# Turning queries, keys and output tiles by VectorE in 32x32 blocks, with three accumulator banks

**Trace summary.** How to read it: one execution, slowest core, us unless ns; L and a number is a source line. 1 busy time by engine, 2 the same in 40 slices (tenths; PEclk the granted TensorE clock), 3 DMA queues, 4 the chain that set the end, 5 groups by cost and what they waited for, 6 DMA issues and landing times.

```text
span 768.5 us, 9511 instructions
## 1 busy us (share of the span) xinstructions
PE 727.9 (95%) x3546; PEld 640.9 (83%) x3546; DVE 519.6 (68%) x716; ACT 355.4 (46%) x478; POOL 267.7 (35%) x163
## 2 busy tenths in 40 slices
PE   6989897987999989999999998999999999999997
PEld 5545587876899978999999997999999998999996
DVE  3779887979867687888956476879875466554000
ACT  5979564646465526445635434554744541110000
POOL 2213175554676642333433341424343250000000
PEclk8999999989999999999999999999999999999999
DMA  5332456666487676556645437656654526667542
GB/s 121 91 93 49 96 202 203 204 210 223 121 265 248 256 236 209 159 171 221 190 144 183 153 104 197 191 181 195 201 173 156 168 85 211 224 213 274 206 178 72
DMA packets 118237, 135.88 MB, mean 177 GB/s; under 512 B 69328, under 2 KB 94352, under 8 KB 112048
## 3 DMA queue, kind: packets, MB, share of 16 engines
q1 hardware_dynamic: 117232, 131.16, 52.9%
q0 software_dynamic: 960, 4.13, 1.9%
HBM read 104.60 MB, written 30.67 MB: 176 GB/s over the span
## 4 chain that ended last, share of the span: by engine, by line
PE 83%; DVE 8%; DMA 5%; SPq 2%; issue 1%; ACT 1%; POOL 1%; DVEq 0%
PE acc_ps L365 19%; PE acc_ps L366 19%; PE acc_ps L367 19%; PE s_ps L324 5%; PE s_ps L325 4%; PE o_ps L338 4%; DMA qk_nat<-in_k 4%; PE o_ps L353 3%; PE o_ps L354 3%; PE o_ps L355 3%; DVE g_hi L653 3%; PE qk_ps L313 2%; PE yt_ps L403 1%; DVE g_lo L655 1%; SPq L223 1%
## 5 line engine op out<-in xcount | busy, mean ns | idle before, releaser
L754 POOL TENSOR_TENSOR prob_lo<-prob,prob_hi 112x896 fp32r<-112x896 f32 x72 | 158.7, 2204 | 132.8 <-DVE prob_hi L590 132.8
L365 PE MATMUL acc_ps<-x_hi,w_hl 128*128 128x448 f32 x384 | 144.8, 377 | 14.9 <-DVE g_lo L655 12.3
L366 PE MATMUL acc_ps<-x_lo,w_hl 128*128 128x448 f32 x384 | 143.3, 373 | 0.0
L367 PE MATMUL acc_ps<-x_hi,w_hl 128*128 128x448 f32 x384 | 143.1, 373 | 0.0
L365 PE MATMUL acc_ps<-g_hi,w_hl 128*128 128x448 f32 x384 | 141.3, 368 | 0.0
L366 PE MATMUL acc_ps<-g_lo,w_hl 128*128 128x448 f32 x384 | 140.7, 366 | 0.0
L367 PE MATMUL acc_ps<-g_hi,w_hl 128*128 128x448 f32 x384 | 140.6, 366 | 0.0
L479 ACT ACTIVATE prob<-s_ps,tanh_scale 112x896 f32<-112x896 f32 x84 | 84.7, 1009 | 67.1 <-PE s_ps L325 65.8
L508 ACT ACTIVATE e_sb<-acc_ps 128x448 f32<-128x448 f32 x64 | 34.8, 544 | 151.7 <-PE acc_ps L367 151.7
L365 PEld LDWEIGHTS acc_ps<-x_hi,w_hl 128*128 128x128 f32 x384 | 74.4, 194 | 23.9 <-POOL w_hl L760 10.1
L482 ACT ACTIVATE prob<-prob,cap_sb 112x896 f32<-112x896 f32 x84 | 87.8, 1045 | 2.7
(11 more groups left out here) (56 smaller groups left out, 1056.6 us busy)
## 6 DMA issues: line engine op xcount, KB each, us to landing
w_hl<-w_split SPq DMA_DIRECT2D x48, 768.0 KB, 4.8
w_hl<-w_split SPq DMA_DIRECT2D x36, 1024.0 KB, 4.9
w_split<-w_hl SPq DMA_DIRECT2D x16, 768.0 KB, 5.5
w_split<-w_hl SPq DMA_DIRECT2D x12, 1024.0 KB, 6.6
w_raw<-in_moe_w_in SPq DMA_DIRECT2D x16, 384.0 KB, 3.8
w_raw<-in_moe_w_out SPq DMA_DIRECT2D x12, 512.0 KB, 4.4
qk_nat<-in_q SPq DMA_DIRECT2D x48, 112.0 KB, 4.9
qk_nat<-in_k SPq DMA_DIRECT2D x48, 112.0 KB, 4.9
```

The lines of the kernel that those rows point to most:

```text
L365: nc.tensor.matmul(acc[:, 0:S], wh, rows_hi(a), start=first and a == 0, stop=False)
L366: nc.tensor.matmul(acc[:, 0:S], wh, rows_lo(a), start=False, stop=False)
L367: last = nc.tensor.matmul(acc[:, 0:S], wl, rows_hi(a), start=False, stop=final and a == blocks - 1)
L754: nc.gpsimd.tensor_tensor(prob_lo[u][:, :, :], prob[u][:, :, :], prob_hi[u][:, :, :].bitcast(F32), ALU.subtract).then_inc(prob_lo_ready, 1)
```

**Starting point.**

| what | before |
|---|---|
| time, median of 3 runs | 767.24 us (766.69 to 769.8) |
| profiled execution: its time, its span | 770.32 us, 768.5 us |
| busy of the span: PE, VectorE, ScalarE, GpSimd | 727.9, 519.6, 355.4, 267.7 us |
| mean granted PE clock | 0.977 |
| 0 to 95 us (batch 0, nothing fed): PE, VectorE, ScalarE busy | 81.97, 68.63, 70.01 us |
| 100 to 190 us (first fed batch, its first-layer tiles): PE, VectorE busy | 77.73, 78.62 us of 90 |
| 275 to 455 us (second fed batch): PE, VectorE busy | 177.33, 131.27 us of 180 |
| 455 to 635 us (third fed batch): PE, VectorE busy | 176.86, 130.15 us of 180 |
| DMA packets, moved | 118237, 135.88 MB; 69328 packets under 512 B |
| queue of SyncE's transfers, share of 16 engines' span | 52.9% |

**Computes.**

```python
# q, k, v: (4, 12, 448, 64); cap: scalar; w_in: (768, 2048); w_out: (2048, 768); all f32
def _attn_ref(q, k, v, cap):
    scale = 1.0 / np.sqrt(q.shape[-1])
    scores = scale * np.matmul(q, k.transpose(0, 1, 3, 2))
    scores = cap * np.tanh(scores / cap)
    scores = scores - np.max(scores, axis=-1, keepdims=True)
    attn = np.exp(scores)
    attn = attn / (np.sum(attn, axis=-1, keepdims=True) + 1e-09)
    return np.matmul(attn, v).astype(np.float32)

def _moe_ref(x, w_in, w_out):
    h = x @ w_in
    g = np.where(h > 0.0, h, np.exp(np.minimum(h, 0.0)) - 1.0)
    return (g @ w_out).astype(np.float32)

# x = attention output, (4, 448, 12, 64) -> (1792, 768); result = _moe_ref(x, w_in, w_out)
```

**Patch.** VectorE turns queries and keys in 32x32 blocks: a head arrives as 14 blocks of 32 tokens with the 64 dimensions of q and of k in four groups of 32 lanes, so that one transpose instruction over 128 partitions gives the turned tile in SBUF. Three heads are loaded ahead, across batches. An output tile is turned by VectorE straight from its accumulator into `y_rows`, and stored in blocks of 32 columns by SyncE, four transfers for a tile, two batches later (at the end for the last). `qk_ps` and `yt_ps` are gone; there are three accumulator banks, and a first-layer tile waits for `g_sum_ready`, the last read of its bank, not for `g_ready`. Lanes 0 to 63 of `q_los`, which meet the low parts of the keys, are zero and written once: low times low is left out, and one of three subtractions of a head is gone. Values are loaded in another order of tokens. The diff, without the declarations of semaphores:

```diff
@@ -47,6 +47,12 @@
 PAIRS = H // 2
 HALF = KF // 2
 CHUNKS = KF + 2 * CO
+HEADS = B * H
+SQ = 32
+NG = S // SQ
+NI = P // SQ
+QKB = 3
+ACCS = 3
 RAW = 2
 RING = 4
 LEAD = 3
@@ -58,8 +64,8 @@
     [[[("h", 0)], [("h", 1)], [("h", 2)]]]
     + [[[("h", t)], [("h", t + 1)], [("h", t + 2)]] for t in (3, 6, 9, 12)]
     + [[[], [("h", 15)], []]]
-    + [[[("y", c, 0)], [("yt", c - 1)] if c else [], [("y", c, 1)]] for c in range(CO - 1)]
-    + [[[], [("yt", CO - 2)], [("y", CO - 1, 0), ("flush",), ("y", CO - 1, 1), ("yt", CO - 1)]]]
+    + [[[("y", c, 0)], [], [("y", c, 1)]] for c in range(CO - 1)]
+    + [[[], [], [("y", CO - 1, 0), ("flush",), ("y", CO - 1, 1)]]]
 )
 PLAIN_GAPS = [[[], [], []]] * (H - 1) + [[[], [], [("flush",)]]]
 
@@ -87,12 +93,12 @@
 
 
 def attention_feed_forward(nc, q, k, v, cap, w_in, w_out, out):
-    q_t = q.rearrange("b h (p c) d -> b h p c d", c=NT)
-    k_t = k.rearrange("b h (p c) d -> b h p c d", c=NT)
-    v_t = v.rearrange("b h (p c) d -> b h p c d", c=NT)
+    q_t = q.rearrange("b h (g t) (j e) -> b h j t g e", t=SQ, e=SQ)
+    k_t = k.rearrange("b h (g t) (j e) -> b h j t g e", t=SQ, e=SQ)
+    v_t = v.rearrange("b h (c p) d -> b h p c d", c=NT)
     w_in_t = w_in.rearrange("(kc p) f -> p kc f", p=P)
     w_out_t = w_out.rearrange("(kf p) c -> p kf c", p=P)
-    out_t = out.rearrange("(b p c) m -> b p c m", b=B, c=NT)
+    out_t = out.rearrange("(b g t) (c i e) -> b i t g c e", b=B, t=SQ, i=NI, e=SQ)
     w_split = nc.dram_tensor("w_split", [CHUNKS, P, 2, HALF * P], F32, kind="Internal").ap()
 
     ctx = ExitStack()
@@ -111,7 +117,8 @@
         tanh_scale = sb("tanh_scale", [P, 1])
         ident = sb("ident", [P, P])
 
-        qk_nat = [sb(f"qk_nat{i}", [T, NT, 2, D]) for i in range(2)]
+        qk_blk = [sb(f"qk_blk{i}", [P, NG, SQ]) for i in range(QKB)]
+        qk_turn = [sb(f"qk_turn{i}", [P, NG, SQ]) for i in range(2)]
         v_nat = [sb(f"v_nat{i}", [T, NT, P]) for i in range(2)]
         k_stack = [sb(f"k_stack{i}", [P, S], F32R) for i in range(2)]
         q_his = [sb(f"q_his{i}", [P, S], F32R) for i in range(2)]
@@ -133,14 +140,11 @@
         e_sb = [sb(f"e_sb{i}", [P, S]) for i in range(2)]
         g_hi = sb("g_hi", [P, KF, S], F32R)
         g_lo = sb("g_lo", [P, KF, S], F32R)
-        y_cols = [sb(f"y_cols{i}", [P, S]) for i in range(2)]
-        y_rows = sb("y_rows", [T, NT, DM])
-
-        qk_ps = pb("qk_ps", [P, 512])
+        y_rows = sb("y_rows", [P, NG, CO, SQ])
+
         s_ps = pb("s_ps", [P, 2, 512])
         o_ps = [pb(f"o_ps{i}", [P, 512]) for i in range(2)]
-        acc_ps = [pb(f"acc_ps{i}", [P, 512]) for i in range(2)]
-        yt_ps = pb("yt_ps", [P, 512])
+        acc_ps = [pb(f"acc_ps{i}", [P, 512]) for i in range(ACCS)]
 
         cap_loaded = sem("cap_loaded")
         cap_inverse = sem("cap_inverse")
@@ -201,7 +204,22 @@
 
         def prob_of(s, u, feed):
 
-            return prob[u] if feed or s % 2 == 0 else y_rows[:, 2 * u:2 * u + 2, 0:S]
+            if feed or s % 2 == 0:
+                return prob[u]
+            spare = y_rows.rearrange("p g c e -> p (g c e)")[0:T, 2 * u * S:2 * (u + 1) * S]
+            return spare.rearrange("p (j n) -> p j n", j=2)
+
+        def acc_h(t):
+
+            return acc_ps[t % ACCS]
+
+        def acc_y(c):
+
+            return acc_ps[(KF + c) % ACCS]
+
+        def turned(n):
+
+            return qk_turn[n % 2].rearrange("p g t -> p (g t)")
 
         def v_cols(i):
 
@@ -216,11 +234,13 @@
         def _(sp):
             sp.dma_start(cap_sb[:, :], cap[None, :].broadcast_to([P, 1])).then_inc(cap_loaded, 16)
 
-            def load_qk(b, s):
-                i, n = s % 2, b * H + s
-                wait(sp, qk_transposed, n - 1)
+            def load_qk(n):
+                b, s, i = n // H, n % H, n % QKB
+                wait(sp, qk_turned, n - QKB + 1)
                 for a, src in enumerate((q_t, k_t)):
-                    sp.dma_start(qk_nat[i][:, :, a, :], src[b, s]).then_inc(qk_loaded[i], 16)
+                    for j in range(2):
+                        lanes = slice((2 * a + j) * SQ, (2 * a + j + 1) * SQ)
+                        sp.dma_start(qk_blk[i][lanes, :, :], src[b, s, j]).then_inc(qk_loaded[i], 16)
 
             def load_v(b, s, feed):
                 i, n = s % 2, b * H + s
@@ -257,11 +277,17 @@
                 sp.dma_start(w_hl[w % RING][:, :, w_cols(w)].bitcast(F32),
                              w_split[w, :, :, w_cols(w)]).then_inc(w_back[w % RING], 16)
 
+            def store_tile(m, c, signal):
+                sp.wait_ge(y_rows_ready, m * CO + c + 1)
+                for i in range(NI):
+                    sp.dma_start(out_t[m, i][:, :, c], y_rows[i * SQ:(i + 1) * SQ, :, c]).then_inc(signal, 16)
+
             def one_batch(b, attention, feed):
 
                 if attention:
-                    load_qk(b, 0)
-                    load_qk(b, 1)
+                    if b == 0:
+                        for n in range(QKB):
+                            load_qk(n)
                     load_v(b, 0, feed)
                 if not feed:
                     for w in range(RAW):
@@ -270,10 +296,12 @@
                     for w in range(LEAD, LEAD + RAW):
                         load_raw(w)
                 for s in range(H):
-                    if attention and s + 2 < H:
-                        load_qk(b, s + 2)
+                    if attention and b * H + s + QKB < HEADS:
+                        load_qk(b * H + s + QKB)
                     if attention and s + 1 < H:
                         load_v(b, s + 1, feed)
+                    if b >= 2 and s < CO:
+                        store_tile(b - 2, s, out_stored)
                     if not feed and s == 0:
                         for w in range(RAW, LEAD):
                             load_raw(w)
@@ -296,27 +324,19 @@
 
             batches(sp, one_batch)
 
-            for tiles, cols in ((CO - 1, slice(0, DM - P)), (CO, slice(DM - P, DM))):
-                sp.wait_ge(y_rows_ready, (B - 1) * CO + tiles + 1)
-                sp.dma_start(out_t[B - 1][:, :, cols], y_rows[:, :, cols]).then_inc(last_stored, 16)
-            sp.wait_ge(last_stored, 32)
+            for c in range(CO):
+                store_tile(B - 1, c, last_stored)
+            sp.wait_ge(last_stored, CO * NI * 16)
 
 
         @block.tensor
         def _(pe):
-            def transpose_qk(b, s):
-                i, n = s % 2, b * H + s
-                pe.wait_ge(qk_loaded[i], 32 * (b * PAIRS + s // 2 + 1))
-                wait(pe, qk_lo_ready, n)
-                for c in range(NT):
-                    src = qk_nat[i][:, c].rearrange("p a d -> p (a d)")
-                    last = nc.tensor.transpose(qk_ps[:, c * T:(c + 1) * T], src, ident[0:T, 0:T])
-                last.then_inc(qk_transposed, 1)
-
             def scores(b, s, u):
                 i, n = s % 2, b * H + s
                 if u == 0:
                     pe.wait_ge(qk_lo_ready, n + 1)
+                    if n == 0:
+                        pe.wait_ge(low_zeroed, 2)
                 wait(pe, tanh_ready, 2 * n + u)
                 for j in range(2):
                     c = 2 * u + j
@@ -379,9 +399,11 @@
                 if t == 0:
                     pe.wait_ge(x_split, (m + 1) * PAIRS - 1)
 
-                if t >= 2:
-                    pe.wait_ge(g_ready, m * KF + t - 1)
-                product(acc_ps[t % 2], t, KI, lambda a: x_hi[:, a, :], lambda a: x_lo[:, a, :], True, True,
+                if t >= ACCS:
+                    pe.wait_ge(g_sum_ready, m * KF + t - ACCS + 1)
+                elif t == 0:
+                    wait(pe, y_rows_ready, m * CO)
+                product(acc_h(t), t, KI, lambda a: x_hi[:, a, :], lambda a: x_lo[:, a, :], True, True,
                         last_rows=(m + 1) * PAIRS if t == 0 else 0)
 
             def output(m, c, h):
@@ -390,19 +412,10 @@
 
                 if c == 0:
                     pe.wait_ge(g_ready, m * KF + (KF if h else KF - 1))
-                if h == 0 and c >= 2:
-                    pe.wait_ge(y_copied, m * CO + c - 1)
-                product(acc_ps[c % 2], w, HALF, lambda a: g_hi[:, h * HALF + a, :],
+                if h == 0 and c >= ACCS:
+                    pe.wait_ge(y_rows_ready, m * CO + c - ACCS + 1)
+                product(acc_y(c), w, HALF, lambda a: g_hi[:, h * HALF + a, :],
                         lambda a: g_lo[:, h * HALF + a, :], h == 0, h == 1)
-
-            def turn(m, c):
-
-                pe.wait_ge(y_copied, m * CO + c + 1)
-                pe.wait_ge(y_rows_ready, m * CO + c + 1)
-                for t in range(NT):
-                    last = nc.tensor.transpose(yt_ps[0:T, t * P:(t + 1) * P],
-                                               y_cols[c % 2][:, t * T:(t + 1) * T], ident[:, :])
-                last.then_inc(y_turned, 1)
 
             def gap(b, items):
                 for item in items:
@@ -410,13 +423,11 @@
                         hidden(b - 1, item[1])
```

(83 more changed lines are left out.)

**Effect.** The edit saved 3.8% of the run time.

The changed kernel takes 739.16 us (median, 738.41 to 739.35) against 767.5 us before: 28 us less, a ratio of 0.962 with a 95% interval of 0.959 to 0.965. The forecast was 723 us with a range of 709 to 742: the time lies in the range, near its upper end, and 16 us of the forecast gain of 44 us did not come.

A forecast was written before the change was run, and what follows sets the result against it. PE was taken to bound the kernel from the second batch on, VectorE only the first fed batch. Savings of 52 us and 8 us given back made 767 - 52 + 8, about 723 us, 8 times in 10 between 709 and 742.

The forecast's parts named there:

- Four transposes of a head cost PE's stream 0.38 us, 48 times, so 18 us: In PE's stream: removing the four transposes of queries and keys saves 0.38 us, 48 times, so 18 us.
- VectorE gains 48 turns and loses 48 subtractions of the same length, so nothing: In VectorE's list: 48 new turns cost about the same as 48 dropped subtractions of 0.62 us.
- It reads SBUF beside a busy GpSimd, so 2 us back: In VectorE's reads of turned tiles: SBUF replaces PSUM, next to busy GpSimd, giving back 2 us.
- The waits for keys go, 11.3 us: At batch starts: PE's 11.3 us of waits for keys vanish, as three heads are loaded ahead across batches.
- The output turn leaves PE: 11 us and 3 us of waits: In PE's stream: output-tile transposes, 0.44 us 24 times, save 11 us; waits for ScalarE's copy save 3.1 us.
- The banks bring 8 of the 12.3 us that PE waited: In first-layer tiles: three banks and earlier release shrink the 12.3 us wait for g_lo to about a third.
- The start costs 5 us: At the kernel's start: eight more issues of 0.62 us ahead of the first raw weights cost 5 us.
- The way to the other side, slow small packets: On the weights' queue: small packets delay split weights 1.5 us in each of 36 fed heads; about 780 us; slower 0.04.

**Why the prediction was right in its direction and 16 us short.**

The main cause of the measured gain is the one that was forecast, PE's shorter stream, and it works where PE sets the pace: in the second and third fed batch PE is busy all but 2 to 3 us before and after, and these two stages shrank by 8.5 and 10.4 us, 18.9 of the 31.3 us between the profiled executions, while PE's busy time in them fell by 16.8 us. Runs show both moves there: with queries and keys turned by PE the two stages were 4.0 and 4.4 us longer at like clock, and with the output tiles turned by PE 3.1 and 2.9 us longer than in the kernel in which the new wait (below) is away. The forecast's own terms for them (24 turns of a head's queries and keys at 0.38 us, 12 turns of an output tile at 0.44 us, 4.6 us of waits for keys and 1.2 us for ScalarE's copies) add up to 20 us.

Most of what did not come is missing in the first two stages, batch 0 and the first fed batch: with the short last stage they had the other 24 us of the forecast, and gained 10.7 us (the last stage 1.6 us). (The profiled execution of the kernel before took 2.8 us more than its median, so these gains add up to 31.3 us and not to 28.) Batch 0 is not PE's to pace (PE busy 74 of 90 us), and in the first fed batch VectorE (173 of 185 us) is as full as PE (172 us). What gained most there is what the forecast put at nothing: with the dropped third subtraction put back alone the kernel took 750.9 instead of 739.2 us, 10 to 12 us more, and in the profiled execution each of the two stages was 5.0 us longer and none behind them. With the turn of queries and keys given back to PE it took 741.1 us, only 2 us more.

| part of the change | forecast, us | measured by undoing it, us |
|---|---|---|
| turn of queries and keys from PE to VectorE | -18, +2 for sources in SBUF | -2, the start included |
| third subtraction dropped | 0, set off against the new turn | -12 (-10 by the ratios) |
| loads three heads ahead, across batches | -11 | -5 |
| output tiles turned by VectorE | -11 -3 +1 | -5 |
| three banks, earlier release | -8 | -5 |
| start: more transfers ahead of the weights | +5 | in the row of the turn; see below |
| sum (forecast with its tenths) | -44 | -29 (whole change: -28) |

The loads were undone in a kernel in which PE turned queries and keys, the others in the changed kernel, and each part carries 2 to 4 us of uncertainty. That they add up to the whole is luck, as the stages of the profiled executions show (us by which each got longer when the part was undone; the last row is the kernel before against the changed one):

| undone | batch 0 | first fed batch | second | third | last |
|---|---|---|---|---|---|
| third subtraction dropped | +5.0 | +5.0 | -1.5 | +0.1 | 0.0 |
| turn of queries and keys | -5.8 | +2.1 | +2.5 | +4.4 | -1.5 |
| loads three heads ahead | +3.0 | +2.5 | -0.1 | -0.4 | +2.2 |
| output turn | -0.2 | +2.5 | -0.4 | +1.1 | +1.2 |
| three banks | +0.9 | +2.4 | -0.8 | +2.3 | 0.0 |
| everything | -1.1 | +11.8 | +8.5 | +10.4 | +1.6 |

In the second fed batch the parts give nothing and the whole 8.5 us. Two reasons can be named: the changed kernel lost 1.5 us of it to a lower clock at its start, which the others did not, and the waits for keys and the lower clock behind them, which the kernel before had at the start of this batch, came back in none of the runs.

- *"Four transposes of a head cost PE's stream 0.38 us, 48 times, so 18 us."* This is the step that failed most. The price in PE's stream was right (the row reads 0.39 us), but it was summed over all four batches of attention. In the second and third fed batch the move was worth it: with PE turning they took 172.3 and 172.6 us, against 168.3 us (with VectorE turning into PSUM, at full clock) and 168.2 us, so 4.0 and 4.4 us of the 4.6 us forecast. In the first fed batch it saved 2.1 us. Batch 0 took 84.7 us with PE turning and 90.5 us with VectorE turning, a loss of 5.8 us: 2.9 us of it is the start, and the two sources in SBUF cost 4.1 us, so the turn itself (0.64 us of VectorE a head) cost nothing that shows.
- *"VectorE gains 48 turns and loses 48 subtractions of the same length, so nothing."* The lengths were right (0.634 against 0.617 us), and the balance hid that the two are separate choices. The dropped subtraction brought 10 to 12 us in the changed kernel. It is not worth that by itself: dropped in the kernel before, it brought 5 us (762.8 against 769.8 us, 5 us by the ratio), and only about 1 us between runs with the same granted clock.
- *"It reads SBUF beside a busy GpSimd, so 2 us back."* Right in kind, too small: turned into PSUM instead, the subtractions fell from 0.93 and 0.72 us to 0.62 us in batch 0, that stage shrank by 4.1 us and the kernel took 735.2 us. In the first fed batch they fell from 0.97 and 1.22 us to 0.62 and 0.63 us and the stage did not move (185.0 against 185.2 us): VectorE's casts of the probabilities took 4 us more there, and the rest became idle time. The Trainium skill, page "SBUF — State Buffer", section "Who interferes with whom", says that a VectorE instruction with two SBUF inputs contends with a GpSimd instruction that reads SBUF, and one with at most one SBUF input, outside the modes that use both ports, doesn't. The trace agrees for these subtractions: with one source in PSUM they took 0.62 to 0.63 us, all 96 of them, and with both in SBUF up to 2.74 us, the longest beside GpSimd's subtractions of 2.1 and 2.8 us.
- *"The waits for keys go, 11.3 us."* They went, but with the old loads put back, in the kernel in which PE turned queries and keys, the time rose by only 5 us (746.1 against 741.1 us), although PE then waited 15.3 us for keys, all of it in the first two stages. So other work would have held PE for most of that time. What the waits of 2.1 and 2.5 us at the later batch starts cost in the kernel before, no run shows: they did not come back.
- *"The output turn leaves PE: 11 us and 3 us of waits."* Undone, it cost 5 us. The change also made a new wait that was not in the forecast: the first tile of a batch takes the bank of the last output tile, and VectorE turns that tile only behind the reciprocals and the split of the batch's last pair. PE stood still 1.9 us three times, and in the 4 us after two of them the granted clock was 0.59 and 0.58 of full speed, so for most of them the lower of PE's two levels, 1.2 and not 2.4 GHz. With the banks going round across batches the kernel took 730.8 us, 8.4 us less. That kernel is 13.6 us faster than the one in which PE turns the output tiles, and 13 us were forecast: with the new wait away, the output part is worth what it was said to be.
- *"The banks bring 8 of the 12.3 us that PE waited."* With two banks and the old release the kernel took 743.9 us, 5 us more, though the whole wait was back (13.0 us); the rest of it was VectorE's own pace.
- *"The start costs 5 us."* Right in kind, too large: a transfer of 448 rows took SyncE 0.48 us to issue and not 0.62 us, and the first raw weights landed in 4.9 us and not 6.3 us, at 13.3 instead of 11.5 us. The second group of scores, which waits behind their split by ScalarE, began at 16.3 us instead of 14.4 us, so the start cost 1.9 us against the kernel before, and 2.9 us against the kernel in which PE turns queries and keys (13.4 us), whose first weights are issued behind half as many transfers. At the end the last matmul was followed by 4.3 us instead of 5.4 us, where 1 us more had been forecast.
- *The way to the other side, slow small packets:* it did not happen. The small packets more than doubled, and with most of them replaced by runs of 1792 bytes the kernel took 738.0 us, the same within the measurement.

That the time fell into the range is in part luck, as the errors lie on opposite sides. By the table, 9 us for the turn with its sources and its start, 8 us for the output part, 6 us for the loads and 3 us for the banks were not earned, and 10 to 12 us for the subtraction were not counted. What stays open is how the first fed batch divides between VectorE's own work and its waiting beside GpSimd (no run took GpSimd's work away), and what the waits for keys at the later batch starts had cost.

**What to carry to other kernels.**

Price a moved instruction stage by stage, on the engine that paces each stage: an engine that is 95% busy in the mean can be off the path in the very stages where the work lands on its neighbour. Here work taken off PE brought its full price in the two batches that PE paces and little in the two stages ahead of them. And check parts undone one at a time by stages, too: their sum can agree with the whole by luck. Do not set a new instruction off against a dropped one of the same length; each is a choice of its own, and here putting the dropped one back cost 10 to 12 us, and the new one cost next to nothing once its result lay in PSUM. When a buffer changes its reader, look at where that read stands in the reader's list: what releases the buffer may come far later than the read itself takes.

**What the runs showed of the hardware.**

- A pause of PE of 1.9 us can cost nearly twice its length: after two of the three in the changed kernel the granted clock was 0.58 to 0.59 over 4 us, in which PE did 12 matmuls instead of 20, so 8 matmuls of 0.20 us were lost besides; after the other it stayed at 1.00. In the five kernels whose three such pauses all lasted 1.9 us the clock fell after seven of 15, and each time 22 matmuls instead of 29 or 30 were done in the 6 us behind the pause; in the two in which PE turned queries and keys (pauses of 1.5, 1.5 and 1.9 us) it fell after none of six. What decides it, no run shows. The Trainium skill, page "TensorE: Matmul & The Clock Gate", section "What's actually happening", describes two states, 1.2 GHz when idle and 2.4 GHz when busy; the trace agrees that the clock granted after such a pause can be lower and shows stretches near half and at full speed.
- VectorE's 32x32 transpose of 128x448 f32 took 0.63 us from SBUF to SBUF, 0.66 us from SBUF to PSUM and 0.65 us from PSUM to SBUF.
- 64 x 448 f32 subtractions of VectorE took 0.62 to 0.63 us with one source in PSUM, and from 0.62 to 2.74 us with both in SBUF; the longest ran beside GpSimd's subtractions.
- 87,198 more packets (205,435 against 118,237), as queries, keys and output tiles came to move in pieces of 128 bytes, raised the share of SyncE's queue from 52.9% to 64.2%; a kernel with 95,611 packets and a share of 56.1% took 738.0 us, against 739.2 us, so they cost little or nothing here.
